# A change to an eight-fold FFT and two-layer feed-forward kernel: full 128-row loads, x ahead of the first matrices, and one load moved ahead of one store

## The chip, the cores and the metric

The kernel runs on one core of one Trainium2 chip. The metric is device time in microseconds (us) of one execution. Smaller is better. The kernel before takes 992.12 us (median of 3 runs).

## The reference

```python
def reference(x, w_in, w_out, alpha, w2_in, w2_out):       # float32
    a = np.fft.fft(np.fft.fft(x, axis=1), axis=2).real     # x: (2, 3008, 256)
    a = a.reshape(6016, 256)
    h = a @ w_in                                           # 256 -> 2048
    g = np.maximum(h, 0) + alpha * np.minimum(h, 0)        # alpha: one number per column
    a = g @ w_out                                          # 2048 -> 256
    h = a @ w2_in                                          # 256 -> 2048
    return (h / (1 + np.exp(-h))) @ w2_out                 # 2048 -> 256
```

## The kernel before

**Start.** The Fourier transform along the 3008 positions is folded by its symmetries. The host only rearranges x: `xfold[b, j]` is a tile of 128 rows by 2064 float32 numbers (two groups of 8 x 129). There are 377 folded positions, so each batch `b` of 2 has three tiles `j` (`ST`): two whole ones and one of 121 rows (`rows(j)`, line 58). In DRAM the third tile has 128 rows too; its last 7 rows repeat position 376, and the rows of the cosine and sine matrices `trig` there are zero.

A tile number is `n = 3b + j`. For each of the six tiles, VectorE (`fold(n)`, line 664) adds and subtracts: L674 twice (1032 columns each), L682 twice (516), L690 and L691 (258), and, at the end, L696 and L697 (129), which need two rotated copies that ScalarE makes (`turn_data`, L513). GpSimd does the other half of the fold (L843 to L864). VectorE cannot run past certain points of `fold(n)` before GpSimd and ScalarE have finished parts of tiles n-1 and n. The input `xin` has three buffers: the load of tile 3 waits until VectorE has read tile 0, and so on (`eo_done`).

Beside it, TensorE first multiplies the small matrices `dm` with `w_in1` (`G_products`, L376): the transform along 256 is merged into the first weight matrix, G. ScalarE copies each piece of G out of PSUM (L521), in the same queue as the rotations: piece 0, the rotations of tile 0, pieces 1 and 2, the u rotation of tile 1, piece 3, its v rotation. Then TensorE runs the rounds of the transform along the positions (`fft_round`, L407), each over the three tiles: rounds 2 (U) and 3 (V) of batch 0; tiles 0 and 1 of round 5 (U of batch 1); round 4 ("mid", the middle column, both batches); the rest of round 5; and round 6 (V of batch 1) in two parts. Round 5 uses the PSUM banks of round 2, so it waits until VectorE has evacuated them (`copy_out(2)`, L721 and L722). In VectorE's program `copy_out(2)` stands behind `fold(4)`, and `copy_out(3)` inside `fold(5)`.

U, V and mid go to DRAM (`store_round`) and come back as chunks of 502 frequencies (`load_uv`, L316, and `load_mid`, L320). There are six chunks.

**Main part.** For each chunk, 16 slots of a first product (L415 to L417, three passes with the operands split in a high and a low part), the activation, and a second product; then the same for the second layer. Weights arrive in pieces through `stage` (`load_piece`, L260).

**The queue of SP.** SyncE (SP) issues every DMA, in the order in which the code stands, and a wait in it holds back all that is behind it. Its code is `@block.sync`: the loads at lines 277 to 299, then the stores and loads at lines 322 to 344. All loads run on the same 16 DMA engines.

Of the kernel before, what the change touches and what calls it, by code (L numbers as in the profile page):

```python
# [45 lines left out]
COS_4N, SIN_4N, COS_2, SIN_2 = range(4)  # L46
ROT_C, ROT_S, EVEN_0, EVEN_2 = range(4)
XB = 3
# [9 lines left out]
def rows(j):  # L58

    return min(P, NP - j * P)  # L60


def build(nc, xfold, trig, turn, dmat, w_in1, w_out1, alpha, w_in2, w_out2, out):
    ctx = ExitStack()
    with ctx:
        def sb(name, shape, dt, stack=ctx):
            return stack.enter_context(nc.sbuf_tensor(name, shape, dt))

        def sem(name):
            return ctx.enter_context(nc.semaphore(name))  # L70
# [20 lines left out]
        xin = sb("xin", [P, XB, 2, 8 * DE], F32, fft)  # L91
# [4 lines left out]
        trig_sb = sb("trig_sb", [P, ST, 4, W], F32, fft)  # L96
        folded = sb("folded", [P, B, ST, 2, 4, DE], F32, fft)
        eo = sb("eo", [P, 2, 8 * DE], F32, fft)
        turn_sb = sb("turn_sb", [P, 2, ST], F32, fft)
# [38 lines left out]
        dm_in, al_in, turn_in = [sem(f"dm_in{r}") for r in range(2)], sem("al_in"), sem("turn_in")  # L138
        w_in = [[sem(f"w_in{n}_{t}") for t in range(KT)] for n in range(F // PIECE)]
        trig_in = [sem(f"trig_in{j}") for j in range(ST)]  # L140
        sin_in = [sem(f"sin_in{j}") for j in range(ST)]
        x_in = [sem(f"x_in{j}") for j in range(XB)]
# [46 lines left out]
        def dve_rounds(r):  # L189

            return sum(kind not in ("G", "mid") for kind, _, _ in ROUNDS[:r + 1])
# [25 lines left out]
        def split_piece_hi(eng, n):  # L217

            hi, _, at = piece_target(n)
            eng.wait_ge(stage_moved[n % 4], 16 * (n // 4 + 1))  # L220
            nc.scalar.activation(hi[:, at:at + PIECE], stage[:, n % 4, :], ACT.Copy).then_inc(piece_hi, 1)
# [30 lines left out]
        def _(sp):  # L252
# [9 lines left out]
            def load_x(n):  # L262
                b, j = divmod(n, ST)
                if n >= XB:
                    sp.wait_ge(eo_done, 2 * (n - XB + 1))
                k = rows(j)
                sp.dma_start(xin[0:k, n % XB], xfold[b, j, 0:k]).then_inc(x_in[n % XB], 16)

            def load_w(n):
                for t in range(KT):  # L270
                    sp.dma_start(w_raw[:, t, n * PIECE:(n + 1) * PIECE],  # L271
                                 w_in1[t * P:(t + 1) * P, n * PIECE:(n + 1) * PIECE]).then_inc(w_in[n][t], 16)

            def load_trig(j):
                sp.dma_start(trig_sb[0:rows(j), j, 0:SIN_2], trig[j, 0:rows(j), 0:SIN_2]).then_inc(trig_in[j], 16)

            sp.dma_start(dm[:, 0], dmat[:, 0]).then_inc(dm_in[0], 16)
            load_w(0)
            sp.dma_start(dm[:, 1], dmat[:, 1]).then_inc(dm_in[1], 16)
            load_x(0)  # L280
            load_w(1)
            sp.dma_start(turn_sb[:, :, :], turn).then_inc(turn_in, 16)
            load_w(2)
            load_x(1)
            load_w(3)
            load_trig(0)
            load_x(2)
            load_trig(1)
            load_trig(2)
            load_x(3)  # L290
            for j in range(ST):
                sp.dma_start(trig_sb[0:rows(j), j, SIN_2], trig[j, 0:rows(j), SIN_2]).then_inc(sin_in[j], 16)
            load_x(4)
            load_x(5)
            sp.dma_start(al[:, :], alpha).then_inc(al_in, 16)
            sp.wait_ge(G_raw_done, 2 * (F // PIECE))
            for t in range(FT):
# [3 lines left out]
            def store_round(r):  # L301
                kind, b, _ = ROUNDS[r]
                sp.wait_ge(act_evac, r - 1)
                if kind == "mid":
                    sp.dma_start(mid_dram[:, 0:NB], mid_out).then_inc(uv_stored[2], 16)
                    return
                sp.wait_ge(dve_evac, dve_rounds(r))
                q = "UV".index(kind)
                sp.dma_start(uv_dram[b * CH:(b + 1) * CH, :, q, :].rearrange("c p n -> p c n"),
                             uv_out[:, q, :].rearrange("p (c n) -> p c n", c=CH)).then_inc(uv_stored[q], 16)  # L310
                if kind == "V":

                    sp.dma_start(mid_dram[b:b + 1, NB:NK], uv_out[0:1, q, NB:NK]).then_inc(uv_stored[q], 16)

            def load_uv(c):
                sp.dma_start(uv[:, :, :], uv_dram[bass.ds(c, 1)].rearrange("o p q n -> (o p) q n")  # L316
                             ).then_inc(uv_in, 16)

            def load_mid(c):
                sp.dma_start(mid_of(c), mid_chunks[bass.ds(c, 1), :].broadcast_to([P, CW])).then_inc(mid_in, 16)  # L320

            store_round(2)
            store_round(3)
            store_round(4)
            for q in range(2):
                sp.wait_ge(uv_stored[q], 16 * (q + 1))
            load_uv(0)
            sp.wait_ge(uv_stored[2], 16)
            load_mid(0)
            sp.wait_ge(G_lo_done, F // PIECE)  # L330
# [627 lines left out]
```

## Time and profile before

| | |
|---|---|
| median of 3 runs | 992.12 us (990.97 to 993.96) |
| the profiled execution's own time | 991.78 us |
| its span | 990.0 us |
| TensorE (PE) busy | 971.5 us, 98% |
| VectorE (DVE) busy | 607.2 us, 61% |
| ScalarE (ACT) busy | 436.7 us, 44% |
| GpSimd (POOL) busy | 333.7 us, 34% |
| TensorE matmuls | 4172 |

The span is the time from the first to the last instruction that the profile shows; 1.78 us of the execution lie around it. TensorE is busy for nearly all of it; 18.5 us of the span are without a matmul. TensorE, weight loads (PEld), VectorE, ScalarE and GpSimd are listed apart; SPq is SyncE's queue.

### The profile page before, as it was taken

How to read it: one execution, taken by the hardware profiler on the slowest of the kernel's cores; microseconds unless marked ns; L12 is line 12 of the kernel's file. 1: busy time of each engine (PE TensorE's matmuls, PEld its weight loads, DVE VectorE, ACT ScalarE, POOL GpSimd, SP SyncE). 2: the span in 40 equal slices, each digit the busy share in tenths (PEclk: the TensorE clock that was granted, in tenths of full speed). 3: DMA queues.
4: the chain of work that ended last, by engine and by line, in shares of the span. 5: the costliest groups of instructions: out<-in, count | busy, mean ns of one | idle time of the engine just before them, and what ended most of it. 6: DMA issues, size and time to landing. Idle time of an engine off the chain costs nothing.

```text
span 990.0 us, 12442 instructions
## 1 busy us (share of the span) xinstructions
PE 971.5 (98%) x4172; PEld 785.6 (79%) x4172; DVE 607.2 (61%) x957; ACT 436.7 (44%) x713; POOL 333.7 (34%) x300
## 2 busy tenths in 40 slices
PE   7799999999999999999999999999999999999998
PEld 3457888888888888888888888888888888888886
DVE  5889988744369844459854458854348854443343
ACT  3458777632147632237642227652217652222221
POOL 4759889700027710017720006730005740000000
PEclk9999999999999999999999999999999999999999
DMA  9653220000010000001000001000001000001001
GB/s 278 173 193 112 65 85 1 12 0 1 1 64 1 2 10 0 0 23 40 0 10 0 0 0 62 0 10 0 0 0 42 0 0 1 1 1 42 1 1 42
DMA packets 17848, 31.47 MB, mean 32 GB/s; under 512 B 3760, under 2 KB 13865, under 8 KB 17062
## 3 DMA queue, kind: packets, MB, share of 16 engines
q1 hardware_dynamic: 17816, 31.07, 10.1%
q8 instruction: 17, 0.28, 0.1%
q14 instruction: 15, 0.12, 0.0%
HBM read 21.79 MB, written 9.26 MB: 31 GB/s over the span
## 4 chain that ended last, share of the span: by engine, by line
PE 94%; DMA 3%; DVE 2%; SPq 0%; issue 0%; ACT 0%; DVEq 0%; ACTq 0%
PE PS L416 31%; PE PS L415 31%; PE PS L417 31%; DMA xin<-xfold_dram 3%; PE PS L407 2%; DVE eo L674 1%; DVE eo L682 0%; DVE h L799 0%; DVE folded L697 0%; DVE eo L690 0%; DVE ab L691 0%; SPq L271 0%; DVE PS L789 0%; ACT neg L608 0%; DVE stage L768 0%
## 5 line engine op out<-in xcount | busy, mean ns | idle before, releaser
L875 POOL TENSOR_TENSOR g_lo<-h,g_hi 128x502 fp32r<-128x502 f32 x192 | 241.6, 1282 | 446.2 <-ACT g_hi L613 446.1
L415 PE MATMUL PS<-g_lo,wo_hi 128*128 128x502 f32 x768 | 299.1, 389 | 0.5 <-ACT uv_out L544 0.5
L416 PE MATMUL PS<-g_hi,wo_lo 128*128 128x502 f32 x768 | 299.4, 390 | 0.0
L417 PE MATMUL PS<-g_hi,wo_hi 128*128 128x502 f32 x768 | 298.6, 389 | 0.0
L620 ACT ACTIVATE h<-PS 128x502 f32<-128x502 f32 x192 | 113.2, 592 | 364.6 <-PE PS L417 364.5
L807 DVE CAST g_hi<-h 128x502 fp32r<-128x502 f32 x192 | 80.5, 420 | 293.3 <-PE PS L417 293.3
L415 PEld LDWEIGHTS PS<-g_lo,wo_hi 128*128 128x128 f32 x768 | 144.4, 188 | 31.3 <-ACT uv_out L544 0.9
L417 PEld LDWEIGHTS PS<-g_hi,wo_hi 128*128 128x128 f32 x768 | 144.5, 188 | 30.0
L416 PEld LDWEIGHTS PS<-g_hi,wo_lo 128*128 128x128 f32 x768 | 144.5, 188 | 29.9
L608 ACT ACTIVATE neg<-PS,slope 128x502 f32<-128x502 f32 x192 | 130.0, 682 | 86.6 <-DVE PS L789 83.4
L799 DVE SCALAR_TENSOR_TENSOR h<-neg,sign,PS 128x502 f32<-128x502 f32 x192 | 139.0, 737 | 11.3 <-ACT neg L608 8.1
L789 DVE TENSOR_TENSOR PS<-a_sb,PS 128x502 f32<-128x502 f32 x192 | 131.6, 686 | 8.9
L809 DVE TENSOR_TENSOR g_lo<-h,g_hi 128x502 fp32r<-128x502 f32 x192 | 130.9, 682 | 6.6
L613 ACT ACTIVATE g_hi<-h 128x502 fp32r<-128x502 f32 x192 | 113.7, 620 | 36.4 <-PE PS L417 25.2
L415 PE MATMUL PS<-x_lo,wi_hi 128*128 128x502 f32 x320 | 124.6, 389 | 0.0
L417 PE MATMUL PS<-x_hi,wi_hi 128*128 128x502 f32 x320 | 124.4, 389 | 0.0
L416 PE MATMUL PS<-x_hi,wi_lo 128*128 128x502 f32 x320 | 124.2, 388 | 0.0
L782 DVE SCALAR_TENSOR_TENSOR a_sb<-u_mid,g_mid,PS 128x502 f32<-128x502 f32 x80 | 58.8, 735 | 18.6 <-PE PS L417 18.6
L417 PEld LDWEIGHTS PS<-x_hi,wi_hi 128*128 128x128 f32 x320 | 60.1, 188 | 12.6
L415 PEld LDWEIGHTS PS<-x_lo,wi_hi 128*128 128x128 f32 x320 | 60.2, 188 | 12.4
L416 PEld LDWEIGHTS PS<-x_hi,wi_lo 128*128 128x128 f32 x320 | 60.3, 188 | 12.1
L417 PE MATMUL PS<-uv_hi,G_hi 128*128 128x502 f32 x160 | 62.4, 390 | 0.0
(84 smaller groups left out, 731.1 us busy)
## 6 DMA issues: line engine op xcount, KB each, us to landing
out_dram<-stage SPq DMA_DIRECT2D x12, 502.0 KB, 3.3
xin<-xfold_dram SPq DMA_DIRECT2D x4, 1032.0 KB, 13.7
stage<-w_out_dram SPq DMA_DIRECT2D x16, 256.0 KB, 2.8
uv_scratch<-uv_out SPq DMA_DIRECT2D x4, 753.0 KB, 5.9
uv<-uv_scratch SPq DMA_DIRECT2D x6, 502.0 KB, 4.1
w_raw<-w_in_dram SPq DMA_DIRECT2D x8, 256.0 KB, 7.4
stage<-w_in_dram SPq DMA_DIRECT2D x8, 256.0 KB, 2.9
xin<-xfold_dram SPq DMA_DIRECT2D x2, 975.6 KB
```

The source lines that it names most:

```text
L415: nc.tensor.matmul(dst, a_hi, b_lo, start=first, stop=False)
L416: nc.tensor.matmul(dst, a_lo, b_hi, start=False, stop=False)
L417: last = nc.tensor.matmul(dst, a_hi, b_hi, start=False, stop=final)
L608: nc.scalar.activation(neg[:, s, :], PS[:, 4 + 2 * i + s, 0:CW], ACT.Relu, scale=slope[:, f:f + 1]).then_inc(neg_done, 1)
L613: nc.scalar.activation(g_hi[:, i, s, :], h[:, i, s, :], ACT.Copy).then_inc(hi1_done, 1)
L620: nc.scalar.activation(h[:, i, s, :], PS[:, 4 + 2 * i + s, 0:CW], ACT.Silu).then_inc(silu_done, 1)
L782: nc.vector.scalar_tensor_tensor(a_sb[:, :], mid_of(c), g_mid[:, f:f + 1], PS[:, set_, 0:CW], ALU.mult, ALU.add).then_inc(a_copied, 1)
L789: nc.vector.tensor_tensor(PS[:, set_ + s, 0:CW], a_sb[:, :], PS[:, set_ + 1, 0:CW], op).then_inc(h_done, 1)
L799: nc.vector.scalar_tensor_tensor(h[:, i, s, :], neg[:, s, :], sign[:, f:f + 1], PS[:, set_ + s, 0:CW], ALU.mult, ALU.add).then_inc(g_done, 1)
L807: nc.vector.tensor_copy(g_hi[:, i, s, :], h[:, i, s, :]).then_inc(hi2_done, 1)
L809: nc.vector.tensor_tensor(g_lo[:, i, s, :], h[:, i, s, :], g_hi[:, i, s, :].bitcast(F32), ALU.subtract).then_inc(lo2_done, 1)
L875: nc.gpsimd.tensor_tensor(g_lo[:, i, s, :], h[:, i, s, :], g_hi[:, i, s, :].bitcast(F32), ALU.subtract).then_inc(lo1_done, 1)
```

## The change

It does three things in SP's program, and nothing elsewhere. The tiles of x and of `trig` with 121 rows are loaded with all 128 rows (the compute still reads 121). The load of x tile 0 is issued first of all, and the order of the other early loads changes: `turn` goes ahead of the second piece of `w_in1`, x tile 2 ahead of its fourth piece, and x tile 3 behind all of `trig`. Later, `load_uv(0)` is issued before `store_round(4)`, the store of the middle column.

```diff
                 if n >= XB:
                     sp.wait_ge(eo_done, 2 * (n - XB + 1))
-                k = rows(j)
-                sp.dma_start(xin[0:k, n % XB], xfold[b, j, 0:k]).then_inc(x_in[n % XB], 16)
+                sp.dma_start(xin[:, n % XB], xfold[b, j]).then_inc(x_in[n % XB], 16)
...
-                sp.dma_start(trig_sb[0:rows(j), j, 0:SIN_2], trig[j, 0:rows(j), 0:SIN_2]).then_inc(trig_in[j], 16)
-
+                sp.dma_start(trig_sb[:, j, 0:SIN_2], trig[j, :, 0:SIN_2]).then_inc(trig_in[j], 16)
+
+            load_x(0)
             sp.dma_start(dm[:, 0], dmat[:, 0]).then_inc(dm_in[0], 16)
             load_w(0)
             sp.dma_start(dm[:, 1], dmat[:, 1]).then_inc(dm_in[1], 16)
-            load_x(0)
+            sp.dma_start(turn_sb[:, :, :], turn).then_inc(turn_in, 16)
             load_w(1)
-            sp.dma_start(turn_sb[:, :, :], turn).then_inc(turn_in, 16)
+            load_x(1)
             load_w(2)
-            load_x(1)
+            load_x(2)
             load_w(3)
             load_trig(0)
-            load_x(2)
             load_trig(1)
             load_trig(2)
-            load_x(3)
             for j in range(ST):
-                sp.dma_start(trig_sb[0:rows(j), j, SIN_2], trig[j, 0:rows(j), SIN_2]).then_inc(sin_in[j], 16)
-            load_x(4)
-            load_x(5)
+                sp.dma_start(trig_sb[:, j, SIN_2], trig[j, :, SIN_2]).then_inc(sin_in[j], 16)
+            for n in range(3, 6):
+                load_x(n)
...
             store_round(3)
-            store_round(4)
             for q in range(2):
                 sp.wait_ge(uv_stored[q], 16 * (q + 1))
             load_uv(0)
+            store_round(4)
             sp.wait_ge(uv_stored[2], 16)
             load_mid(0)
```

SP's queue at the start of the program, before (x tiles are `xin`, G's inputs `dm` and `w_raw`, the rotation factors `turn_sb`, the matrices `trig_sb`; a row with x2 stands for two DMAs):

```order
L277 DMA dm<-dmat_dram 128x256
L271 DMA w_raw<-w_in_dram 128x512 x2
L279 DMA dm<-dmat_dram 128x256
L267 DMA xin<-xfold_dram 128x2064
L271 DMA w_raw<-w_in_dram 128x512 x2
L282 DMA turn_sb<-turn_dram 128x6
L271 DMA w_raw<-w_in_dram 128x512 x2
L267 DMA xin<-xfold_dram 128x2064
L271 DMA w_raw<-w_in_dram 128x512 x2
L275 DMA trig_sb<-trig_dram 128x1131
L267 DMA xin<-xfold_dram 121x2064
L275 DMA trig_sb<-trig_dram 128x1131
```

and now, where the lines of the same code stand one lower or more:

```order
L266 DMA xin<-xfold_dram 128x2064
L277 DMA dm<-dmat_dram 128x256
L270 DMA w_raw<-w_in_dram 128x512 x2
L279 DMA dm<-dmat_dram 128x256
L280 DMA turn_sb<-turn_dram 128x6
L270 DMA w_raw<-w_in_dram 128x512 x2
L266 DMA xin<-xfold_dram 128x2064
L270 DMA w_raw<-w_in_dram 128x512 x2
L266 DMA xin<-xfold_dram 128x2064
L270 DMA w_raw<-w_in_dram 128x512 x2
L274 DMA trig_sb<-trig_dram 128x1131 x3
L290 DMA trig_sb<-trig_dram 128x377 x3
```

The first x tile has moved ahead of the first matrices, the third ahead of the last two pieces of `w_raw`, and no row has 121 partitions any more.

SP's queue where chunk 0 is stored and loaded, before:

```order
L309 DMA uv_scratch<-uv_out 128x3x502 [waits dve_evac,act_evac] x2
L313 DMA mid_scratch<-uv_out 1x753
L305 DMA mid_scratch<-eo 2x753 [waits act_evac]
L316 DMA uv<-uv_scratch 128x1004 [waits uv_stored_V,uv_stored_U]
L320 DMA x<-mid_scratch 128x502 [waits uv_stored_mid]
```

and now:

```order
L307 DMA uv_scratch<-uv_out 128x3x502 [waits dve_evac,act_evac] x2
L311 DMA mid_scratch<-uv_out 1x753
L314 DMA uv<-uv_scratch 128x1004 [waits uv_stored_V,uv_stored_U]
L303 DMA mid_scratch<-eo 2x753 [waits act_evac]
L318 DMA x<-mid_scratch 128x502 [waits uv_stored_mid]
```

The load of chunk 0 (`uv`) no longer stands behind the middle column's wait for ScalarE (`act_evac`), and the middle column's store now stands behind the wait for U and V to have landed in DRAM.

## Rows read from the trace of the kernel before

**Rows 1.** The chain that ended last, in order of time: start us, us, what.

```profile
0.77 0.41 SPq L277
...
2.64 7.40 DMA xin<-xfold_dram
...
14.22 19.68 DMA xin<-xfold_dram
...
47.79 17.47 PE PS L407 x48
```

**Rows 2.** Timeline, TensorE around its restart: start us, us, instruction, [idle before, releaser].

```profile
47.79 0.58 PE L407 MATMUL PS<-trig_sb,folded 128*128 128x377 f32 x1 [3.74 <-DVE uv_out L722]
```

**Rows 3.** Timeline, VectorE: the starts of tiles 1 to 4, and of copy_out(2).

```profile
15.81 1.67 DVE L674 TENSOR_TENSOR eo<-xin 128x1032 f32<-128x1032 f32 x1
25.91 1.23 DVE L674 TENSOR_TENSOR eo<-xin 121x1032 f32<-121x1032 f32 x1 [3.01 <-DMA xin<-xfold_dram]
33.92 1.24 DVE L674 TENSOR_TENSOR eo<-xin 128x1032 f32<-128x1032 f32 x1 [2.13 <-DMA xin<-xfold_dram]
39.74 1.67 DVE L674 TENSOR_TENSOR eo<-xin 128x1032 f32<-128x1032 f32 x1
46.75 0.54 DVE L721 TENSOR_TENSOR uv_out<-cos_part,PS 128x377 f32<-128x377 f32 x1
```

**Rows 4.** Stretches: length, PE, PEld, DVE, ACT, POOL busy; clock, DMA share, GB/s.

```profile
6.00:8.00 2.00, 2.00 (x3) 0.82 (x3) 0.00 (x0) 0.00 (x0) 0.00 (x0) 1.00 1.00 404
...
20.00:22.00 2.00, 2.00 (x6) 0.94 (x5) 1.90 (x3) 1.00 (x3) 2.00 (x3) 1.00 1.01 215
30.00:32.00 2.00, 2.00 (x5) 1.03 (x4) 1.69 (x4) 0.33 (x1) 1.37 (x3) 0.62 0.67 260
```

**Rows 5.** Timeline, start of the program: TensorE and ScalarE.

```profile
5.68 6.75 PE L376 MATMUL PS<-w_raw,dm 128*128 128x512 f32 x9 [5.68 <-DMA w_raw<-w_in_dram]
...
11.65 1.28 ACT L521 ACT_TABLE_LOAD   x1 [11.65 <-DMA turn_sb<-turn_dram]
...
13.44 0.59 ACT L521 ACTIVATE w_raw<-PS 128x512 f32<-128x512 f32 x1
13.92 0.91 ACT L513 ACTIVATE turned<-ab,turn_sb 128x258 f32<-128x258 f32 x2
```

**Rows 6.** Timeline, GpSimd: tile 1's first and last instruction, tiles 3 and 4's first.

```profile
20.86 0.41 POOL L843 TENSOR_TENSOR folded<-eo 128x129 f32<-128x129 f32 x1
25.03 0.19 POOL L864 COPY folded<-folded 128x2 f32<-128x2 f32 x1
...
36.51 0.52 POOL L843 TENSOR_TENSOR folded<-eo 128x129 f32<-128x129 f32 x1 [1.30 <-DVE eo L690]
44.80 0.41 POOL L843 TENSOR_TENSOR folded<-eo 128x129 f32<-128x129 f32 x1
```

**Rows 7.** Timeline, the way of chunk 0 from the stores to the first product.

```profile
58.35 0.26 SPq L305 DMA_DIRECT2D mid_scratch<-eo  x1
58.71 0.37 SPq L316 DMA_DIRECT2D uv<-uv_scratch  x1
59.67 0.37 SPq L320 DMA_DIRECT2D x<-mid_scratch  x1
62.38 1.04 ACT L571 ACTIVATE x_hi<-uv 128x1004 fp32r<-128x1004 f32 x1 [0.86 <-DMA uv<-uv_scratch]
63.45 1.20 DVE L752 TENSOR_TENSOR x_lo<-uv,x_hi 128x1004 fp32r<-128x1004 f32 x1 [0.54 <-ACT x_hi L571]
64.91 0.58 PE L415 MATMUL PS<-x_lo,G_hi 128*128 128x502 f32 x1
66.08 0.74 DVE L782 SCALAR_TENSOR_TENSOR a_sb<-x,g_mid,PS 128x502 f32<-128x502 f32 x1 [1.43 <-PE PS L417]
```

**Rows 8.** DMA issues in 58 to 60 us: KB each, us from issue to landing.

```profile
x<-mid_scratch SPq DMA_DIRECT2D x1, 251.0 KB, 5.9
```

## The prediction

> **What bounds the kernel now.** I read the chain that ended last first. After some 76 us it is TensorE's matmuls to the end, which the change does not touch, so only the start is in play. There the chain runs through loads of x and VectorE's folding of it: x tile 0 takes 7.40 us to land, x tile 3 takes 19.68 us, and then TensorE starts at 47.79 and works without a break for 17.47 us [rows 1]. TensorE had gone idle 3.74 us before that, and what let it go on was VectorE's `copy_out(2)` (L722) [rows 2]. `copy_out(2)` stands in VectorE's program behind `fold(4)`, so the speed of VectorE through tiles 0 to 4 sets the start of the main part.
>
> Next, VectorE's starts of tiles [rows 3]. It waits 3.01 us for tile 2 and 2.13 us for tile 3; between the other tiles it has no wait for a load. Taking the waits off, tile 1 lasted from 15.81 to 22.90 (7.09 us), tile 2 5.88, tile 3 5.82, tile 4 7.01. Tiles 2 and 3 are the quick ones because GpSimd had caught up during the waits; where both work, the same instruction takes longer (L674 1.67 us against 1.23 [rows 3]).
>
> Why are the loads late? The stretches [rows 4] say that the 16 DMA engines moved 404 GB/s at 6 to 8 us, when only 128-row transfers were under way, and 215 GB/s at 20 to 22 us, behind the 121-row tile 2, with the engines just as busy (1.01). At 30 to 32 us, when little but 121-row transfers was left, their share was 0.67. That is near 11/16 (0.69), and 121 rows are 11 times 11. I read this as 121-row loads running on 11 engines; the 128-row tile behind them waits for those 11. It explains a factor of 0.69, and the rate fell by 0.53 (215/404); what the rest is, no row tells, and rival C lives on that.
>
> The Trainium skill has a rule for the count ("DMA: Bandwidth & Descriptors", section "Why a DMA increments its semaphore by 16 and not by 1"): a transfer is spread over the largest number of engines, up to 16, that divides its rows. By it the slow rate would be 404 x 11/16 = 278 GB/s; the row has 215, and the row decides.
>
> **The change part by part.** I add up the shift of TensorE's restart at 47.79, then of its first product at 64.91 [rows 7], behind which all moves with it.
>
> *Loads of 128 rows.* They add 7 rows to each of six transfers, under 0.16 MB, or 0.4 us of the engines at 404 GB/s. An x tile is 128 x 2064 numbers of 4 bytes (1.06 MB), half a piece of `w_raw` 128 x 512 (0.26 MB), each half of `dm` 0.13 MB. By 10.04 us (2.64 + 7.40) `dm`, the first piece and x tile 0 had landed, 1.84 MB; at 404 GB/s that is 4.6 us, so 4.7 us from the first issue (0.77) were start-up [rows 1, 4]. In the new order x tile 2 ends 5.0 MB, which lands at about 0.8 + 4.7 + 12.4 = 17.9 us, and x tile 3 ends 8.9 MB, at 27.5 us. VectorE wants tile 2 at about 22.8 and tile 3 at about 29.9 (below). Both waits go: **-5.14 us**. Tile 3 now stands behind all of `trig`, and still has 2 us to spare.
>
> *GpSimd beside every tile.* Without the waits GpSimd no longer catches up. Tiles 2 and 3 then take 7.09, as tile 1 did: 1.21 and 1.27 more, **+2.48 us**.
>
> *x first.* VectorE can start tile 0 some 2 to 4 us earlier. But its last two instructions wait for ScalarE's rotation, which started at 13.92, right behind the copies of G's first piece (the last at 13.44) [rows 5]. Those wait for TensorE, which now starts behind 1.06 MB more: up to 2.6 us after 5.68. It had done the eight passes of piece 0 by about 5.68 + 8/9 x 6.75 = 11.7, so 1.7 us of that are slack, used so far by the table load that waited for `turn_sb` until 11.65 [rows 5]; `turn_sb` now lands earlier. So tile 0, which ended at about 15.8, where tile 1 starts [rows 3], moves by +1.1 at worst (14.3 + 0.2 against 13.44), by -0.4 at best (start 1 us later only, table load done before). I take **+0.4**. x first by itself thus gains nothing at the end of tile 0.
>
> *What it does gain.* While VectorE waits there, GpSimd can do part of tile 0 which used to run against tile 1. Tile 1 then lies between the quick 5.88 and the slow 7.09; I take 6.5, **-0.6** (ends 0 and -1.2).
>
> Restart: 0.4 - 5.14 + 2.48 - 0.6 = -2.86 us.
>
> *Chunk 0 ahead of mid.* From the restart to the first product TensorE, VectorE and ScalarE do what they did. The load of chunk 0 was issued at 58.71, right after mid's store at 58.35, and ScalarE then waited 0.86 us for it and VectorE 0.54 for ScalarE (`x_hi`, `x_lo`) [rows 7]. TensorE had no idle time there, and ended its round just as `x_lo` did (64.65), so this is worth 0 to 0.54: **-0.2**. The price is that mid's store waits for V's landing. Mid's load took 5.9 us [rows 8], so it landed at 65.6, half a microsecond before L782 used it at 66.08 [rows 7]. Mid's round follows `fold(5)`, of which `copy_out(3)`, whose result is stored as V, is an inner part; V's store therefore has the head start it had, and I put this at 0.
>
> Sum: -2.86 - 0.2 = **-3.1 us**. Against the profiled execution's own 991.78 us (span 990.0 and 1.78 around it) that is **988.7 us**. That execution lies 0.34 us under the median of the runs shown, 992.12. The ends of the terms give -4.8 (987.0) and -1.6 (990.2).
>
> **The rivals.**
>
> *A, no change that can be told: G holds the rotations.* ScalarE's order puts tile 1's rotation behind G's third piece. If TensorE's late start passes through in full, tile 0 loses 1.1 us, tile 1 its 0.6 of gain and some 0.5 of waiting more: -5.14 + 2.48 + 1.6 = -1.1, **990.7 us**. For it: the copies wait for TensorE. Against: the 1.7 us of slack.
>
> *B, slower: GpSimd becomes the bound.* VectorE may run ahead of GpSimd by about a tile only. From GpSimd's start of tile 3 to that of tile 4 it took 8.29 us (36.51 to 44.80) against VectorE, while tile 1, mostly beside an idle VectorE, took 4.36 (20.86 to 25.22) [rows 6]. At 8.29 a tile the end of tile 4 would be 16.2 + 4 x 8.29 = 49.4 instead of 46.75, +2.6, and tile 5 would take 1.2 more (8.29 - 7.09): +3.8, **995.6 us**. It decides from (46.75 - 16.2)/4 = 7.6 us a tile. Against it: tiles 1 and 4 took 7.09 and 7.01 with GpSimd at work, and a part of the 8.29 is waiting for VectorE.
>
> The Trainium skill is harsher ("SBUF — State Buffer", section "Who interferes with whom"): a VectorE instruction with two inputs in SBUF and a GpSimd instruction that reads SBUF exclude each other for a whole instruction. If nothing of theirs overlapped, a tile would take 5.88 + 4.36 = 10.2 us and the kernel about 1002 us; VectorE's 7.09 for tile 1 [rows 3] speaks against the strict sum.
>
> *C, the change doesn't do what it says: the row count is not what slows the loads.* Tiles 3 and 4 have 128 rows and were slow as well. If 215 GB/s is what loads get after 16 us for another reason, the 3.9 MB from x tile 2's end to tile 3's take 18 us instead of 9.7, tile 3 lands at 34 to 36 instead of 33.92, and what tile 2 gains is lost again: about **992.4 us**, no change. Against: the share of 0.67.
>
> **How the numbers follow.** About 0.3%, or 3.0 us, is what a measurement of this kernel can tell from no change; faster means under 989.1, slower over 995.1. The forecast has 0.66; its value is 0.4 us inside that bound, and of its spread 0.54 lies under it and 0.12 above. A has 0.18 and C 0.09, all within 0.3%. B has 0.07 and is slower by 3.8. So faster 0.54, same 0.39, slower 0.07. The range goes from the forecast's good end to beyond A: 986.9 to 991.3. It leaves out B, C and the tails.
>
> **What would show it.** Right: no wait of VectorE for x after tile 0; 128-row loads at about 400 GB/s past 16 us; all of x and `trig` landed before 35 us; tiles of VectorE near 7 us; TensorE's restart near 44.9 and first product near 61.8. Tile 0 should still end near 16 us, though it starts near 6 to 8. Wrong: tile 0 ending after 17 us (A), VectorE's tiles at 8 us with waits for GpSimd (B), or loads at 215 GB/s (C). A wait of L782 for mid would be a step that I priced at 0.

## The result, and the profile after

| | before | changed |
|---|---|---|
| median | 992.12 us (990.97 to 993.96, 5 runs) | 986.1 us (985.89 to 986.36, 5 runs) |
| ratio, 95% interval | | 0.9943 [0.9931, 0.9956] |
| the profiled execution's own time | 991.78 us | 985.89 us |
| span | 990.0 us | 984.1 us |
| TensorE's restart behind `copy_out(2)` | 47.79 | 42.15 |
| TensorE's first product | 64.91 | 59.69 |

The kernel is faster by 5.9 us in the profiled execution, where 3.1 was forecast; its 986.1 us lie under the forecast's range (986.9 to 991.3). The time came from where it was expected, the start: 5.64 us at the restart, of which 0.42 was lost again by the first product. From the first product to the last matmul it took 0.5 us less than before, and the forecast had no term for that. That time is 920.0 us in eight of the profiled executions of this study and 920.4 to 920.7 in the other six; what parts them stays open.

The lines of the changed kernel stand two lower. The chain that ended last (start us, us, what) answers to [rows 1]. No landing of x is left in it. It now begins with G on TensorE, goes to ScalarE's rotation of tile 1 behind G's last piece, and then along GpSimd. It does not pass through TensorE's restart any more: from GpSimd's tile 4 it goes to ScalarE (tile 4's rotation, the split of G in `G_hi`, its part of `copy_out(3)`), to VectorE's `copy_out(3)` (L723) and tile 5, and so to TensorE's last 28 matmuls before the first product.

```profile
1.70 5.55 DMA w_raw<-w_in_dram
7.38 15.67 PE PS L374 x32
23.57 0.91 ACT turned L511 x2
24.54 1.54 POOL folded L858
...
43.51 2.45 ACT G_hi L529 x4
46.36 0.61 DVE uv_out L723
...
50.40 9.23 PE PS L405 x28
```

Timeline of VectorE, which answers to [rows 3]: the end of tile 0, the starts of tiles 1 to 4 and of `copy_out(2)`:

```profile
14.33 0.29 DVE L694 TENSOR_TENSOR folded<-turned 128x129 f32<-128x129 f32 x1 [3.10 <-ACT turned L511]
14.54 0.29 DVE L695 TENSOR_TENSOR folded<-turned 128x129 f32<-128x129 f32 x1
14.74 1.23 DVE L672 TENSOR_TENSOR eo<-xin 128x1032 f32<-128x1032 f32 x1
...
21.06 0.37 DVE L694 TENSOR_TENSOR folded<-turned 128x129 f32<-128x129 f32 x1 [1.11 <-ACT turned L511]
...
21.55 1.44 DVE L672 TENSOR_TENSOR eo<-xin 121x1032 f32<-121x1032 f32 x1
...
27.74 1.27 DVE L672 TENSOR_TENSOR eo<-xin 128x1032 f32<-128x1032 f32 x1 [0.45 <-DMA xin<-xfold_dram]
...
34.23 1.44 DVE L672 TENSOR_TENSOR eo<-xin 128x1032 f32<-128x1032 f32 x1
...
41.11 0.53 DVE L719 TENSOR_TENSOR uv_out<-cos_part,PS 128x377 f32<-128x377 f32 x1
```

The waits of 3.01 and 2.13 us for x have become one of 0.45. Tile 0 now ends on a wait of 3.10 us for ScalarE's rotation, and tile 1 on one of 1.11 us (L694 at 21.06), which it did not have before. Taking the wait for x off, tiles 1 to 4 last 6.81, 5.74, 6.49 and 6.88 us; without its wait for the rotation tile 1 is 5.70.

Stretches (length, PE, PEld, DVE, ACT, POOL busy; clock, DMA share, GB/s), which answer to [rows 4]. The loads keep over 400 GB/s until x is in (421 at 28 to 30 us), and the clock does not fall at 30 us:

```profile
20.00:22.00 2.00, 2.00 (x6) 0.82 (x5) 0.94 (x3) 1.63 (x4) 1.89 (x4) 1.00 1.02 406
30.00:32.00 2.00, 2.00 (x8) 1.23 (x7) 1.97 (x4) 2.00 (x6) 1.92 (x4) 1.00 0.59 150
```

Timeline of ScalarE at tile 1's rotations, and of GpSimd (they answer to [rows 5, 6]). The u rotation starts at 20.13 behind the copies of G's third piece, and VectorE's 1.11 us of waiting end with it. The v rotation (at 23.57) stands behind the copies of G's fourth piece, and those wait for TensorE; GpSimd waits 1.28 us for it, and from there works without a pause, 7.0 us a tile (27.09, 34.11, 41.19):

```profile
20.13 0.90 ACT L511 ACTIVATE turned<-ab,turn_sb 128x258 f32<-128x258 f32 x2
...
23.07 0.60 ACT L519 ACTIVATE w_raw<-PS 128x512 f32<-128x512 f32 x1 [1.12 <-PE PS L374]
```

```profile
24.54 1.54 POOL L858 TENSOR_TENSOR folded<-turned 128x128 f32<-128x128 f32 x1 [1.28 <-ACT turned L511]
...
27.09 0.47 POOL L841 TENSOR_TENSOR folded<-eo 121x129 f32<-121x129 f32 x1
...
34.11 0.47 POOL L841 TENSOR_TENSOR folded<-eo 128x129 f32<-128x129 f32 x1
...
41.19 0.41 POOL L841 TENSOR_TENSOR folded<-eo 128x129 f32<-128x129 f32 x1
```

Timeline of the way to the first product, which answers to [rows 7]: VectorE's tile 5, its work on G behind that, and chunk 0.

```profile
42.02 1.63 DVE L672 TENSOR_TENSOR eo<-xin 121x1032 f32<-121x1032 f32 x1
...
50.27 3.63 DVE L703 TENSOR_TENSOR G_lo<-stage,G_hi 128x512 fp32r<-128x512 f32 x4
51.14 0.37 SPq L314 DMA_DIRECT2D uv<-uv_scratch  x1
52.73 0.26 SPq L303 DMA_DIRECT2D mid_scratch<-eo  x1
...
55.77 1.05 ACT L569 ACTIVATE x_hi<-uv 128x1004 fp32r<-128x1004 f32 x1
...
58.24 1.20 DVE L750 TENSOR_TENSOR x_lo<-uv,x_hi 128x1004 fp32r<-128x1004 f32 x1
...
59.69 0.47 PE L413 MATMUL PS<-x_lo,G_hi 128*128 128x502 f32 x1
```

`x_hi` and `x_lo` wait for no load any more. VectorE comes straight from its own work to `x_lo`, 7.97 us behind the start of `G_lo`. Before, it was 8.60. But tile 5 lasts 8.25 us (42.02 to 50.27), where the same two rows of before stand 7.19 apart:

```profile
47.66 1.25 DVE L674 TENSOR_TENSOR eo<-xin 121x1032 f32<-121x1032 f32 x1
...
54.85 3.64 DVE L705 TENSOR_TENSOR G_lo<-stage,G_hi 128x512 fp32r<-128x512 f32 x4
```

So 1.06 us more and 0.63 less make the 0.42 that were lost (the 0.01 is rounding).

TensorE's clock differs there too. Before, it had stood still for 3.74 us ahead of the restart, and the granted clock was 0.64 at 48 to 50 us and 0.50 at 50 to 52 (of its levels, 1.2 and 2.4 GHz, the lower for most of this stretch). In the changed kernel it had stood still for 1.51 us, and the clock was 1.00. Stretches, before and after:

```profile
50.00:52.00 2.00, 2.00 (x4) 1.08 (x4) 1.97 (x5) 2.00 (x6) 1.69 (x4) 0.50 0.42 151
```

```profile
44.00:46.00 2.00, 2.00 (x8) 0.98 (x6) 1.77 (x3) 2.00 (x5) 1.92 (x4) 1.00 0.59 220
```

This did not set the changed kernel's time: in two more executions, e3 and e5 below, the clock fell to 0.50 behind the restart, TensorE then worked through without the stops of 0.89 and 0.59 us that the first one has, and the way to the first product took the same 17.5 us.

### The profile page after: what moved, and what is told of

It is laid out like the page before. It is cut to its first block, busy times and chain, and to the rows that moved or that the text cites. A ratio compares the mean times of both kernels' runs of the same rounds, so it can differ in the third digit from the quotient of the medians.

```text
span 984.1 us, 12442 instructions
## 1 busy us (share of the span) xinstructions
PE 967.5 (98%) x4172; PEld 783.4 (80%) x4172; DVE 606.6 (62%) x957; ACT 436.2 (44%) x713; POOL 335.0 (34%) x300
## 4 chain that ended last, share of the span: by engine, by line
PE 95%; POOL 2%; DVE 1%; DMA 1%; ACT 1%; issue 0%; SPq 0%; ACTq 0%; DVEq 0%
PE PS L413 31%; PE PS L414 31%; PE PS L415 31%; PE PS L374 2%; PE PS L405 1%; DMA w_raw<-w_in_dram 1%; POOL folded L858 0%; POOL ab L850 0%; ACT G_hi L529 0%; POOL folded L842 0%; POOL folded L859 0%; POOL folded L855 0%; POOL eo L851 0%; DVE h L797 0%; ACT turned L511 0%
## 5 line engine op out<-in xcount | busy, mean ns | idle before, releaser
L611 ACT ACTIVATE g_hi<-h 128x502 fp32r<-128x502 f32 x192 | 113.9, 620 | 36.1 <-PE PS L415 27.5
L415 PEld LDWEIGHTS PS<-x_hi,wi_hi 128*128 128x128 f32 x320 | 60.1, 188 | 12.6
L780 DVE SCALAR_TENSOR_TENSOR a_sb<-u_mid,g_mid,PS 128x502 f32<-128x502 f32 x80 | 58.8, 735 | 18.2 <-PE PS L415 18.2
## 6 DMA issues: line engine op xcount, KB each, us to landing
xin<-xfold_dram SPq DMA_DIRECT2D x6, 1032.0 KB, 10.2
```

The lines of the kernel that those rows point to most:

```text
L415: last = nc.tensor.matmul(dst, a_hi, b_hi, start=False, stop=final)
L611: nc.scalar.activation(g_hi[:, i, s, :], h[:, i, s, :], ACT.Copy).then_inc(hi1_done, 1)
L780: nc.vector.scalar_tensor_tensor(a_sb[:, :], mid_of(c), g_mid[:, f:f + 1], PS[:, set_, 0:CW], ALU.mult, ALU.add).then_inc(a_copied, 1)
```

## The experiments

Three questions were open. Which part of the change brings the time? Why do tiles 2 and 3 not take the 7 us that were forecast with GpSimd beside them: because GpSimd waits for ScalarE there, so that a rate which the two engines share (theory P) leaves VectorE more, or for another reason? And does G's later start (7.38 for 5.68) cost anything (theory G)? Runs of one chip: e1 to e4; e5 to e8; e9 to e12.

| run | median us (range) | before there | ratio, 95% interval |
|---|---|---|---|
| e1, full rows, old order | 987.46 (986.4 to 988.64) | 991.12 | 0.9963 [0.995, 0.9976] |
| e2, new order, 121 rows | 994.59 (993.36 to 996.43) | 991.12 | 1.0039 [1.0026, 1.0051] |
| e3, changed, mid's store first | 986.4 (985.85 to 987.38) | 991.12 | 0.9956 [0.9943, 0.9968] |
| e4, changed, x behind the first G inputs | 987.48 (987.0 to 988.08) | 991.12 | 0.9965 [0.9952, 0.9978] |
| e5, the changed kernel again | 986.13 (985.45 to 986.88) | 990.69 | 0.9946 [0.993, 0.9962] |
| e6, v rotation of tile 1 early | 985.76 (985.44 to 987.63) | 990.69 | 0.995 [0.9933, 0.9967] |
| e7, ScalarE's `copy_out(3)` early | 986.03 (985.22 to 986.63) | 990.69 | 0.9944 [0.9928, 0.996] |
| e8, e3 again | 987.18 (986.78 to 987.38) | 990.69 | 0.9957 [0.9941, 0.9972] |
| e9, e1 with less GpSimd work | 984.74 (984.01 to 985.67) | 991.11 | 0.9928 [0.9902, 0.9953] |
| e10, changed, 126 rows | 992.12 (991.33 to 995.12) | 991.11 | 1.0006 [0.9993, 1.0019] |
| e11, rotations ahead of G's copies | 985.81 (985.49 to 987.96) | 991.11 | 0.9947 [0.9926, 0.9967] |
| e12, e11, x tile 1 and e7's edit | 984.08 (983.81 to 984.41) | 991.11 | 0.9922 [0.9903, 0.9941] |

### e1: the full rows alone

Before, with these three lines (and the two for `trig`, in the same way):

```diff
-                k = rows(j)
-                sp.dma_start(xin[0:k, n % XB], xfold[b, j, 0:k]).then_inc(x_in[n % XB], 16)
+                sp.dma_start(xin[:, n % XB], xfold[b, j]).then_inc(x_in[n % XB], 16)
```

> The kernel before, with the 128-row loads alone. Theory W (the two waits of VectorE for x were nearly all, and the 121-row loads made them): both waits gone, TensorE's restart behind copy_out(2) at 42 to 44.5 instead of 47.79, and 3 to 5 us less than before. Theory X (x ahead of the first matrices is what gave the head start): the waits go but tiles 1 to 4 take 7.1 us each, restart at 44 or later, 2 to 3 us less than before. Theory C (the row count is not what slows the loads): x tile 3 still lands near 34 us, no change.

Measured: 3.7 us faster than before. The row count alone brings most of the gain. Theory W has the waits and the time; theory X has the length of the tiles. VectorE's timeline has no wait for x behind tile 0, and its tiles start 7.00, 7.02 and 7.00 us apart (35.99 is tile 4):

```profile
14.97 1.67 DVE L673 TENSOR_TENSOR eo<-xin 128x1032 f32<-128x1032 f32 x1
...
21.97 1.67 DVE L673 TENSOR_TENSOR eo<-xin 121x1032 f32<-121x1032 f32 x1
...
28.99 1.67 DVE L673 TENSOR_TENSOR eo<-xin 128x1032 f32<-128x1032 f32 x1
...
35.99 1.67 DVE L673 TENSOR_TENSOR eo<-xin 128x1032 f32<-128x1032 f32 x1
```

Here the forecast's "GpSimd beside every tile" (7.09 each) is right. GpSimd's tiles 1 and 2 end at 27.08 and 34.09, where the changed kernel has 27.14 and 34.15. So between these two executions GpSimd is no further on in the changed kernel; only VectorE is, by 0.4 us at tile 2's start and by 1.9 at `copy_out(2)` (41.11 against 43.00). In this execution of e1 tile 0 ended early, at 14.97 against 15.81 before and 15.74 in e4; against e4 the changed kernel's GpSimd is 0.7 us ahead and its VectorE 2.6.

### e2: the new order alone

The changed kernel, with x and `trig` loaded by `0:rows(j)` as before.

> The changed kernel with the loads of 121 rows put back. Theory W: VectorE waits for x tiles 2 and 3 again, and G's last pieces now stand behind the 121-row tile 2, so TensorE ends G later than 23 us; restart at 46 to 49, within 2 us of before in time. Theory X: at least 2 us less than before. Theory C: as the changed kernel, 986 us.

Measured: 3.5 us slower than before, further than any of the three theories; G behind the 121-row tile, which theory W names, is what the trace shows. The two parts don't add up: -3.7 and +3.5 alone, -4.7 together (e3, on the same chip). The timelines of TensorE, ScalarE and VectorE show how. x tile 2 with its 121 rows now stands ahead of G's last piece of `w_raw`; G waits 3.14 us for it and ends at 30.39, ScalarE's rotations of tiles 1 and 2 start at 30.92, and VectorE waits 4.71 us for them:

```profile
23.66 6.73 PE L375 MATMUL PS<-w_raw,dm 128*128 128x512 f32 x8 [3.14 <-DMA w_raw<-w_in_dram]
```

```profile
30.92 1.70 ACT L512 ACTIVATE turned<-ab,turn_sb 128x258 f32<-128x258 f32 x4
```

```profile
32.66 0.30 DVE L695 TENSOR_TENSOR folded<-turned 121x129 f32<-121x129 f32 x1 [4.71 <-ACT turned L512]
```

Not all of this is the load's landing. TensorE did those last eight passes at a granted clock of 0.50 to 0.55 (24 to 30 us), near the lower of its two levels, in 6.73 us; e10, next, waits 2.49 us for the same load, keeps 1.00 and takes 3.70 us for the same passes.

### e10: 126 rows, on 14 engines if the count sets them

```diff
+def ld(j):
+    return 126 if j == ST - 1 else P
...
-                sp.dma_start(xin[:, n % XB], xfold[b, j]).then_inc(x_in[n % XB], 16)
+                sp.dma_start(xin[0:ld(j), n % XB], xfold[b, j, 0:ld(j)]).then_inc(x_in[n % XB], 16)
...
```

> The changed kernel with 126 rows loaded of each third tile instead of 128 (121 are needed). If a transfer runs on the largest number of engines up to 16 that divides its rows: 14 engines, 9 rows each, share near 0.875 where such a transfer is alone. If only the count of engines mattered, x tile 2 would take 16/14 of its time, and the time is that of the changed kernel, 986 to 986.5 us. If rows that don't lie 8 to an engine slow every engine, as the 215 GB/s beside 121 rows suggest: under 300 GB/s again while they run, G's last piece and x tile 3 several us later, 987.5 to 991 us.

Measured: 992.12, as slow as before (1.0006). The run that it differs from by the row count alone is e2 (1.0039). The stretches:

```profile
18.00:20.00 2.00, 2.00 (x6) 0.76 (x4) 1.90 (x3) 0.60 (x1) 1.88 (x2) 1.00 1.05 244
20.00:22.00 2.00, 0.50 (x2) 0.00 (x0) 0.47 (x2) 1.39 (x3) 1.41 (x3) 1.00 1.02 264
...
32.00:34.00 2.00, 2.00 (x8) 1.24 (x7) 0.00 (x0) 1.70 (x4) 1.10 (x4) 1.00 0.86 359
```

The share of 0.86 at the end is near 14/16, as 0.67 was near 11/16 [rows 4], so the shares fit a number of engines that the count of rows sets. But at 18 to 22 us all engines are busy and still move only 244 to 264 GB/s, where full rows get over 400. Of the 8.2 us by which e2 lies over e3 (994.59 and 986.4), 126 rows give some 2.5 back (992.12; the kernel before has 991.1 on both chips), and e2's lower clock in G may be a part of these. VectorE still waits 5.16 us for x tile 3, which it starts at 34.61. So the count of engines is not the whole loss: with a part tile in the queue the busy engines are slower too. Why was not tried.

### e3 and e8: mid's store ahead of chunk 0's load again

```diff
             store_round(3)
+            store_round(4)
...
             load_uv(0)
-            store_round(4)
```

> The changed kernel with mid's store put back ahead of chunk 0's load. If the move is worth nothing (TensorE's last round and VectorE's splits of G end as late as chunk 0's high part): within 0.3 us of the changed kernel. If it is worth what it promised (0.2 to 0.5 us): first product later by that, 986.3 to 986.6 us. In the changed kernel chunk 0's load was issued 1.6 us ahead of mid's store; the low part of chunk 0 waited 0.9 us for VectorE, not for the load.

> The same kernel as in the first series, mid's store ahead of chunk 0's load, now on the same chip as the changed kernel. The earlier trace had its first product 0.18 us after the changed kernel's and its restart 0.18 us after too, so that the move itself showed nothing: the same time to 0.3 us.

Measured: 986.4, not to be told from the changed kernel, and 987.18, where five of the six runs lie over all six of e5's. The traces show no cost of the old order: from the restart to the first product it takes 17.5 us in e3 and e8, as in the changed kernel and in e5. In e3 ScalarE waits 0.86 us for the load of chunk 0 again, as before the change, but VectorE is not held up by that: it comes to `x_lo` without a wait, 7.96 us behind `G_lo`, since its tile 5 was slow (8.25 us) here too.

```profile
56.93 1.04 ACT L569 ACTIVATE x_hi<-uv 128x1004 fp32r<-128x1004 f32 x1 [0.86 <-DMA uv<-uv_scratch]
...
58.41 1.20 DVE L750 TENSOR_TENSOR x_lo<-uv,x_hi 128x1004 fp32r<-128x1004 f32 x1
```

Where tile 5 takes 7.2 us something is left: in e1 (old order) `x_lo` stands 8.18 us behind `G_lo`, in e4 (new order) 7.98. But TensorE ran at 0.64 and 0.50 of its clock at 44 to 48 us in e1, which makes the middle column and its store late, and at 1.00 in e4; in e9 (old order, tile 5 7.07 us, clock 1.00) VectorE waits for nothing either. That the order alone is worth something was not shown. The 1.05 us by which e8's median lies over e5's are not behind the restart: in the profiled executions e8's restart (43.49 against 42.84) and its first product (61.02 against 60.38) are both later by 0.64 to 0.65 us, and tile 0 had already ended 0.64 later. Why all of e8's runs lie high stays open; only one of them has a trace.

### e4: x tile 0 behind the first matrices again

```diff
-            load_x(0)
             sp.dma_start(dm[:, 0], dmat[:, 0]).then_inc(dm_in[0], 16)
             load_w(0)
             sp.dma_start(dm[:, 1], dmat[:, 1]).then_inc(dm_in[1], 16)
+            load_x(0)
```

> The changed kernel with the first piece of w_raw and dm ahead of x tile 0. Theory G (after the change the chain runs through G on TensorE, the rotations of ScalarE and GpSimd, so that G's start behind x is now the cost): TensorE starts near 5.7 instead of 7.38, G ends near 21.5 instead of 23.05, tile 1's v rotation 1 to 1.5 us earlier, restart 0.5 to 1.3 us earlier, 985 us. Theory X (VectorE's and GpSimd's head start on tile 0 counts): x tile 0 lands near 8.5 to 9.5, GpSimd has less done when tile 1 starts, restart 0.5 to 1.5 us later, 987 us.

Measured: 987.48, as e1 and 1.1 us over e3 on the same chip. G starts at 5.12 and ends at 22.61, earlier than in the changed kernel, and the kernel is slower: whatever G's later start costs, x first brings more, and theory G falls (e12, below, starts G at 8.30 and is the fastest). The times alone would not carry this, as e8, the kernel of e3 in another series, has 987.18. In the traces e4's restart is at 44.79, those of the changed kernel, e3, e5 and e8 at 42.15 to 43.49; its first product is at 61.28, theirs at 59.69 to 61.02. VectorE's tiles are 7.00 us each, as in e1. So what the new order adds to the full rows (e4's time is e1's) belongs to x being first.

### e5: the changed kernel again

> The changed kernel itself, on the chip of the three that follow: 985.5 to 987 us, the reference for them.

Measured: 986.13. In its profiled execution (986.53) tile 0 ended at 15.32, where the first one had 14.74; e3 had 14.93 and e8 15.96. The next reading shows what moves it.

### What sets the end of tile 0 in the changed kernel

TensorE starts G at 7.3 to 7.6 each time. Weight loads of TensorE (start us, us) in the changed kernel:

```profile
10.07 0.34 PEld L374 LDWEIGHTS PS<-w_raw,dm 128*128 128x128 f32 x1 [0.52 <-issue]
10.86 0.19 PEld L374 LDWEIGHTS PS<-w_raw,dm 128*128 128x128 f32 x1 [0.44 <-issue]
```

and in e8:

```profile
12.87 0.34 PEld L374 LDWEIGHTS PS<-w_raw,dm 128*128 128x128 f32 x1 [0.52 <-issue]
13.50 0.19 PEld L374 LDWEIGHTS PS<-w_raw,dm 128*128 128x128 f32 x1 [0.29 <-issue]
```

A weight load falls from 0.34 to 0.19 us, about the step from 1.2 to 2.4 GHz, at 10.9 in one execution and at 13.5 in the other, after G's passes had run from 7.38 and 7.62. (The granted clock is printed as 1.00 for all of this stretch; the durations show the step.) With it come the end of G's first piece, ScalarE's copies, the rotation behind them, and VectorE's wait: in e8

```profile
15.55 0.29 DVE L694 TENSOR_TENSOR folded<-turned 128x129 f32<-128x129 f32 x1 [4.60 <-ACT turned L511]
```

where the changed kernel had 14.33. The profiled executions' own times go the same way: 985.89 with the step at 10.9, 987.22 with it at 13.5. In the six that share this order of loads (the changed kernel, e3, and e5 to e8) the later the step, from 10.6 (e6) to 13.5 (e8), the later tile 0 ends, from 14.53 to 15.96. e11, below, tries it: with the rotation ahead of G's copies tile 0 ends early although the step is late.

### e6: tile 1's v rotation early on ScalarE

```diff
-                if n > 1:
-                    turn_data(1, (n - 2,))
+                if n == 2:
+                    turn_data(1)
```

> The changed kernel; ScalarE makes both rotations of tile 1 behind G's third piece, so that GpSimd does not wait for the fourth. Theory P (VectorE and GpSimd share a fixed rate of some 7.0 us a tile, and x first pays because VectorE gets further ahead of GpSimd while GpSimd waits for that rotation): VectorE's tile 2 goes from 5.7 to about 7, its lead over GpSimd is lost, restart 0.5 to 1.5 us later, time the same to 1 us longer. Theory G (the chain through G, the rotation and GpSimd bounds): GpSimd's end of tile 1 at 25 to 26 instead of 27.14, restart and first product 1 to 1.5 us earlier, about 985 us.

Measured: 985.76, not to be told from e5's 986.13. GpSimd's wait is gone and it ends tiles 1 to 3 at 24.84, 32.87 and 39.88 instead of 27.14, 34.15 and 41.23. VectorE loses what GpSimd gains: its tiles 2 to 4 take 6.50 (without 0.11 of waiting), 6.83 and 7.00 us instead of 5.74, 6.49 and 6.88, as the starts of tiles 2 to 4 and of `copy_out(2)` show:

```profile
21.34 1.44 DVE L672 TENSOR_TENSOR eo<-xin 121x1032 f32<-121x1032 f32 x1
...
27.95 1.48 DVE L672 TENSOR_TENSOR eo<-xin 128x1032 f32<-128x1032 f32 x1
...
34.78 1.67 DVE L672 TENSOR_TENSOR eo<-xin 128x1032 f32<-128x1032 f32 x1
...
41.78 0.54 DVE L719 TENSOR_TENSOR uv_out<-cos_part,PS 128x377 f32<-128x377 f32 x1
```

The restart is 0.7 us later than in the changed kernel, and tile 5 is 1.05 us shorter (7.20). The two go with GpSimd's place: it ends tile 4 3.1 us behind VectorE's start of tile 5 in e6, e1, e4 and before, with tile 5 at 7.2 us, and 4.8 us behind in the changed kernel and e3, with 8.25. What VectorE gains by running ahead of GpSimd it gives back, in part, at tile 5.

### e7: ScalarE's part of `copy_out(3)` ahead of the split of G

```diff
             turn_data(4)
-            split_G_hi(1)
             copy_cos_part(3)
             copy_out(3)
+            split_G_hi(1)
```

> The changed kernel; ScalarE evacuates round 3 before it splits G's second half, not after. The trace of the changed kernel has VectorE waiting 0.36 us (L723) and TensorE 0.89 us (mid) for that evacuation. If the stretch from the restart to the first product is bound by VectorE's program: first product 0.3 to 0.4 us earlier, about 985.7 us. If TensorE's last rounds bind there: no change.

Measured: 986.03, as e5. From the restart to the first product it takes 17.2 us instead of 17.5, the 0.3 to 0.4 of the first theory: VectorE's program sets that stretch. The time does not show it, as tile 0 ended late in this execution (15.81). Little is to be had from TensorE's stops in mid's round (0.89 us for ScalarE's `copy_out(3)`, 0.59 for VectorE's tile 5); e3 and e5, without these stops, take 17.5 too.

### e9: less work on GpSimd

e1, without GpSimd's two instructions for the even terms of V in each tile (set to zero once); V's even terms are left out of the result.

```diff
-                nc.gpsimd.tensor_tensor(to[:, 1, EVEN_0], eo3[0:k, 1, 0], eo3[0:k, 1, 1], ALU.subtract)
-                nc.gpsimd.tensor_tensor(to[:, 1, EVEN_2], eo3[0:k, 1, 0], eo3[0:k, 1, 1], ALU.add)
```

> The kernel of the first run (before with 128-row loads), without GpSimd's two even terms of V (two additions of 129 columns a tile, 0.41 us each where nothing is beside them); they are set to zero once at the start, so V is not computed in full. That kernel's VectorE took 7.00, 7.02 and 7.00 us for tiles 1 to 3. Theory P (the two engines share a fixed rate): 6.3 to 6.6 us a tile, restart 1.5 to 2.5 us earlier. If VectorE's own program took 7.0 us a tile: still 7.0, no change.

Measured: 6.4 us faster than before, where e1 gained 3.7. VectorE's program is the same, and its tiles shrink from 7.00 to 6.44 us:

```profile
22.33 1.67 DVE L673 TENSOR_TENSOR eo<-xin 121x1032 f32<-121x1032 f32 x1
...
28.77 1.67 DVE L673 TENSOR_TENSOR eo<-xin 128x1032 f32<-128x1032 f32 x1
```

VectorE has no wait in these tiles in either run; its instructions are shorter (L690 0.42 us for 0.68). GpSimd's work thus costs VectorE time, as theory P has it, and e6 (earlier GpSimd work, slower VectorE) says the same; that VectorE's work costs GpSimd time was in the rows of before (4.36 us a tile mostly alone, 7.0 beside VectorE). A fixed rate that the two share is not shown: in e9 GpSimd stands still for 1.1 to 1.3 us in each tile, and in the changed kernel VectorE's tile 3 takes 6.49 us beside a GpSimd that takes 7.02 without a pause.

### e11 and e12: the rotations ahead of G's copies

e11 takes ScalarE's rotations out from behind G: tile 0's ahead of G's first piece, tile 1's behind the first and third. e12 also loads x tile 1 ahead of the second piece of `w_raw` and has e7's edit.

```diff
             for n in range(F // PIECE):
+                if n == 0:
+                    turn_data(0)
...
                 if n == 0:
-                    turn_data(0)
-                if n > 1:
-                    turn_data(1, (n - 2,))
+                    turn_data(1, (0,))
+                if n == 2:
+                    turn_data(1, (1,))
```

> The changed kernel; ScalarE rotates tile 0 ahead of G's first piece and tile 1's u part ahead of the second, so that neither waits for TensorE. Theory R (what held the end of tile 0 at 14.5 to 16 us was ScalarE's queue behind TensorE's G, which moves with the moment at which TensorE's clock rises): tile 0 ends near 12, tile 1 starts when x tile 1 lands (14.3), the spread of that start over executions is gone, GpSimd has done tile 0 by then, restart 1.5 to 3 us earlier, 983 to 985 us. If the shared rate of 7.0 us a tile decides from the landing of x on, whatever ScalarE does: restart within 0.7 us, 985.5 us or more.

> As the run before, with x tile 1 ahead of G's second piece too, and ScalarE's evacuation of round 3 ahead of its split of G's second half. Theory R: tile 1 starts near 12.5 to 13, restart another 1 us earlier, first product another 0.3 us: 982 to 984 us, unless TensorE, whose G now ends near 25, becomes the bound: its rounds 2 and 3 need 15.7 us, so no restart before 41, and 984 to 985 us.

Measured: e11 985.81, the same as the changed kernel. VectorE ended tile 0 at 12.6, although TensorE's step came as late as 13.4, and then waited 1.85 us for x tile 1 until 14.49. Its restart is at 42.54, so the second of the two outcomes came, not theory R's: an earlier end of tile 0 alone brings nothing. e12 takes that wait away and is the fastest, 984.08, 7.0 us under before on its chip. Its timelines (VectorE at the start of tile 1, TensorE's restart):

```profile
12.62 1.44 DVE L674 TENSOR_TENSOR eo<-xin 128x1032 f32<-128x1032 f32 x1
```

```profile
41.36 6.70 PE L405 MATMUL PS<-trig_sb,folded 128*128 128x377 f32 x20 [0.74 <-DVE uv_out L722]
```

Tile 1 starts 2.1 us earlier than in the changed kernel, of which the restart keeps 0.8 (41.36 against 42.15). The first product comes 1.85 us earlier (57.84), since tile 5 takes 7.19 us here and not 8.25. VectorE's tile 2 is the long one there, 7.85 us with 0.89 of waiting for a rotation; but TensorE stands still for only 0.74 us ahead of its restart, so no more than that is left at this place before TensorE itself is the bound. e12 has three edits over the changed kernel, and which of them brings how much was not taken apart beyond e11 and e7.

## Why the prediction was wrong: the place was right, the sizes of two terms were not

The place and the direction were right: the row count slowed the loads, VectorE's waits for x went, and TensorE restarted earlier. The size was too small: -5.64 at the restart where -2.86 stood, and 986.1 us is outside the range. That -5.64 is near the 5.14 us of the waits is chance: e1, which takes the same waits away, has -3.74. By the terms:

| term | forecast | measured |
|---|---|---|
| waits for x | -5.14 | -4.69 |
| "GpSimd beside every tile" (tiles 2, 3) | +2.48 | +0.53 |
| "x first" (end of tile 0) | +0.4 | -1.07 |
| "What it does gain" (tile 1) | -0.6 | -0.28 (-1.39 and +1.11 of waiting) |
| tile 4 | 0 | -0.13 |
| restart | -2.86 | -5.64 |
| chunk 0 ahead of mid, to the first product | -0.2 | +0.42 |

**Waits for x.** Right. x tile 3 landed at 27.7, where 27.5 was estimated; 0.45 us of wait are left because VectorE reached it 2.6 us sooner than forecast.

**GpSimd beside every tile** is the step that failed first, by 1.95 of the 2.8 us. It took one duration, 7.09, for all tiles. That is what the same loads give in the old order (e1, e4: 7.00). With x first, VectorE gets further ahead of GpSimd, which stands still for a while (1.28 us in one wait) and then works at the pace that it has in e1; VectorE's tile beside that takes 5.74 us. e6, which takes GpSimd's wait away, brings tiles 2 to 4 back to 6.50, 6.83 and 7.00; e6 and e9 show that the tile's time depends on how much GpSimd does beside it. Which instructions of the two hold each other up was not tried.

**x first** is the second, off by 1.47 us. The forecast let the end of tile 0 hang on G's copies, as it does, and put `turn_sb` landing earlier at 0.4 us at best. It was 0.53: the table load, released by TensorE's first passes and no longer by `turn_sb`, began at 11.12 instead of 11.65, and the rotation at 13.39 instead of 13.92. The other half comes from VectorE itself: GpSimd was done with more of tile 0 while VectorE waited, and the last instruction (L695) took 0.29 us, where its like before took 0.74. But this term also depends on the execution. In the six profiled executions that share this order of loads, tile 0 ends at 14.53 to 15.96, as TensorE's quick passes come early or late; the forecast's 16.2 is just past the late end, and the first execution, at 14.74, was an early one.

**What it does gain.** Tile 1's own work took 5.70 us, quicker than the forecast's quick end (5.88). The forecast had no wait in it; VectorE waited 1.11 us there for the u rotation, which stands behind G's third piece. The two nearly cancel, so the small miss of this term is luck.

**Chunk 0 ahead of mid.** The wait went, as stated, and L780 (L782 of before) waits for no load of mid, as priced. That TensorE, VectorE and ScalarE "do what they did" from the restart on is what failed: tile 5 took 1.06 us more, as GpSimd was further behind, and TensorE's clock was another. And since VectorE was late, the old order would have cost nothing either (e3).

**The rivals.** A (G holds the rotations) describes the chain of the changed kernel, which does pass through G and a rotation. Half of its price came: in tile 1 VectorE waited 1.11 us for a rotation, where A had some 0.5. The other half did not: tile 0 ended earlier. The wait of 1.28 us that GpSimd had for a rotation was worth nothing when e6 took it away. B (GpSimd the bound at 8.29 a tile) did not come: GpSimd needs 7.0. A part of the 8.29 was waiting for VectorE, as was said against it. C fell with e1: 121 rows were the reason. Yet its doubt was sound: 11 engines of 16 do not explain 215 GB/s, and e10 shows that 14 would have given back some 2.5 of 8.2 us.

The Trainium skill's rule of exclusive use ("SBUF — State Buffer", section "Who interferes with whom"), at its strictest 10.2 us a tile, is again not borne out: in e1 the pair takes 7.0 for the 5.88 that VectorE and the 4.36 that GpSimd need mostly apart. That the two interfere, e9 shows.

## What to carry to other kernels

Load whole 128-row tiles and let the host pad them: a tile of 121 or 126 rows was loaded, with the full tiles queued with it, at 215 to 264 GB/s where over 400 were to be had, and a better order of loads only paid once that was gone (e2 was slower than before). When a wait is taken from one of two engines that slow each other, price the steps behind it by how far that engine is ahead of its partner, not by one duration for all, and look for the place where the lead is paid back. And look at what stands ahead in an in-order queue: moving the rotations out from behind G's copies gave nothing by itself (e11), and some 2 us more than the change together with the load they need and e7's edit (e12).

## What the runs showed of the hardware that was not expected

- With a tile of 126 rows in the queue, loads still run at 218 to 264 GB/s with all engines busy (e10, 14 to 22 us; 215 with 121 rows before), against 406 to 421 for 128 rows.
- VectorE and GpSimd, both kept supplied, settle to a period of 7.00 us a tile (e1, e4); with two instructions less on GpSimd, which then stands still for 1.1 to 1.3 us a tile, it is 6.44 (e9).
- The step of TensorE from slow to quick passes came between 10.6 and 13.5 us in executions whose first pass was at 7.3 to 7.6, and with a queue that hangs on it the kernel's time moved by 1.3 us (985.89 and 987.22).
